# Attention products in two insertions a unit, four inner blocks at a time in the last layers, three chunks written out

## The edit

Three things are changed.

1. In a unit, TensorE's attention work stood after slots 0, 1, 5, 6 and 8. It now stands after slots 5 and 8 (and, in the first unit of a chunk, the transposed keys stay ahead of slot 1). The key-value product writes the bank `VAL` instead of `MISC`, so it waits for `g_ready`, and slot 7 waits for the state that VectorE makes of it. The queries and keys of the next unit are transposed in the insertion after slot 8, the keys into the bank `FAR`. ScalarE takes the keys in slot 0, VectorE makes the next state in slot 6.
2. In the last layers four hidden blocks are followed by four projections, where it was two and two. Two more sets of buffers (`q_full`, `q_hi`, `q_lo`) lie over the tiles of `x`, and the results are taken at the fourth block.
3. The loop over chunks 2, 3 and 4 is written out on the sync, TensorE, ScalarE and VectorE queues.

```diff
+        q_full = late.put("q_full", [P, 2, TOK])        # and q_hi, q_lo
+        QUAD = 4
+        def squares(f):
+            k = f % QUAD
+            return [x[:, k % 2, :] for x in ((g_full, g_hi, g_lo) if k < 2 else (q_full, q_hi, q_lo))]
...
             def pair_levels(n):
-                for l in (6, 5, 4):
-                    pair_level(l)
-                at_least(pe, sup.sem, sup.after(n - 1, 3))
-                for l in (2, 3):
+                for l in reversed(LEVELS):
...
-            def attention(c, g, slot):
+            def attention(c, m, g, slot):
                 n = c * G + g
                 if slot == 1 and g == 0:
                     pe.wait_ge(xlo_ready, c * KC)
-                if slot == 0 and g > 0:
-                    transpose_block(rf, tr_rf, TR, [(blk.sem, blk_after(n, "rF3")), (kh_ready, n)])
-                    at_least(pe, y_ready, n)
+                    transpose_block(kg, tr_kg, TR, [(blk.sem, blk_after(n, "kG0")), (td_ready, n + 1)])
+                elif slot == 5:
+                    pe.wait_ge(g_ready, m * F1 + FPU * g + 2)
+                    key_value(n - 1, (g - 1) % 2, VAL)
+                    pair_levels(n)
+                    transpose_keys(n)
+                elif slot == 8 and g == G - 1:
+                    ...
+                    attend(n, c, g)
+                elif slot == 8:
+                    transpose_block(rf, tr_rf, TR, [(blk.sem, blk_after(n + 1, "rF3")), (kh_ready, n + 1)])
+                    pe.wait_ge(near.sem, near.after(n, 12))
                     nc.tensor.transpose(psum[0:HD, MISC, TB_COLS], tb[:, :, :], ident[:, :]).then_inc(tr_tb, 1)
-                elif slot == 1:
-                    transpose_block(kg, tr_kg, TR, [(blk.sem, blk_after(n, "kG0")), (td_ready, n + 1)])
-                    key_value(n - 1, (g - 1) % 2)
-                elif slot == 5:
-                    pair_levels(n)
-                elif slot == 6:
-                    transpose_keys(n)
-                elif slot == 8:
-                    ...
                     attend(n, c, g)
+                    transpose_block(kg, tr_kg, FAR, [(blk.sem, blk_after(n + 1, "kG0"))])
...
+                        if slot == 7:
+                            pe.wait_ge(sup.sem, sup.after(c * G + g - 1, 3))
                         feed(m, FPU * g + slot // 3, slot % 3)
...
-            with pe.Fori(2, NC - 1) as c:
+            for c in range(2, NC - 1):
...
-                for f in range(0, F2, 2):
+                for f0 in range(0, F2, QUAD):
+                    for f in range(f0, f0 + QUAD):
+                        hidden(t, f, parity)
+                    for f in range(f0, f0 + QUAD):
+                        if f0 > 0:
+                            project(t, f - QUAD, first_tile)
...
                 if slot == 0:                            # ScalarE
                     take_rf(n, TR)
+                    act.wait_ge(y_done, n)
                     take_totals(n, MISC)
+                    take_kg(n, FAR)
                 elif slot == 1:
-                    take_kg(n, TR)
...
                     next_level(n, 6)                     # VectorE, slot 4
-                    next_state(n - 1, (g - 1) % G)
                 elif slot == 5:
...
                 elif slot == 6:
+                    next_state(n - 1, (g - 1) % G, VAL)
                     result_in_blocks(dve, tt, n, c, g, 1)
```

More of the change, by code:

```diff
@@ L113, in build_program @@
         rd_early = Region(common.at - 4 * TOK).put("rd_early", [HD, B, C])
+        late = Region(x_at)
+        q_full = late.put("q_full", [P, 2, TOK])
+        q_hi = late.put("q_hi", [P, 2, TOK], F32R)
+        q_lo = late.put("q_lo", [P, 2, TOK], F32R)
+        assert late.at <= common.at
         g_full = common.put("g_full", [P, 2, TOK])
@@ L515, in _ @@
             store_x2(0)
-            with sp.Fori(2, NC - 1) as c:
+            for c in range(2, NC - 1):
                 window(c, 0)
@@ L735, in attention @@
                     pe.wait_ge(xlo_ready, c * KC)
-                if slot == 0 and g > 0:
-                    transpose_block(rf, tr_rf, TR, [(blk.sem, blk_after(n, "rF3")), (kh_ready, n)])
-                    at_least(pe, y_ready, n)
-                    nc.tensor.transpose(psum[0:HD, MISC, TB_COLS], tb[:, :, :], ident[:, :]).then_inc(tr_tb, 1)
-                elif slot == 1:
-                    transpose_block(kg, tr_kg, TR, [(blk.sem, blk_after(n, "kG0")), (td_ready, n + 1)])
-                    key_value(n - 1, (g - 1) % 2)
-                elif slot == 5:
-                    pair_levels(n)
-                elif slot == 6:
-                    transpose_keys(n)
-                elif slot == 8:
[L751 to L755, removed]
+                    transpose_block(kg, tr_kg, TR, [(blk.sem, blk_after(n, "kG0")), (td_ready, n + 1)])
[5 more added lines that the diff above has]
+                elif slot == 8 and g == G - 1:
+                    pe.wait_ge(kh_ready, n + 1)
+                    pe.wait_ge(ysm.sem, ysm.after(n, 7))
+                    pe.wait_ge(y_ready, n)
+                    transpose_x(c, 0)
+                    attend(n, c, g)
+                elif slot == 8:
+                    transpose_block(rf, tr_rf, TR, [(blk.sem, blk_after(n + 1, "rF3")), (kh_ready, n + 1)])
+                    pe.wait_ge(near.sem, near.after(n, 12))
+                    nc.tensor.transpose(psum[0:HD, MISC, TB_COLS], tb[:, :, :], ident[:, :]).then_inc(tr_tb, 1)
                     attend(n, c, g)
+                    transpose_block(kg, tr_kg, FAR, [(blk.sem, blk_after(n + 1, "kG0"))])
             def transpose_next(n, tb_bank):
@@ L865, in chunk @@
                         if first:
-                            attention(c, g, slot)
+                            attention(c, m, g, slot)
+                        if slot == 7:
+                            pe.wait_ge(sup.sem, sup.after(c * G + g - 1, 3))
                         feed(m, FPU * g + slot // 3, slot % 3)
                         if not first:
-                            attention(c, g, slot)
+                            attention(c, m, g, slot)
                 transpose_rest(c, last)
@@ L906, in project @@
                 pe.wait_ge(qlo_ready, t * F2 + f + 1)
+                _, s_hi, s_lo = squares(f)
                 for j in range(J):
@@ L912, in project @@
                     cols = slice(j * P, (j + 1) * P)
-                    last = three(psum[:, j, 0:DM], g_hi[:, f % 2, cols], g_lo[:, f % 2, cols],
+                    last = three(psum[:, j, 0:DM], s_hi[:, cols], s_lo[:, cols],
                                  w4_hi[:, f, :], w4_lo[:, f, :], f == 0, f == F2 - 1)
@@ L920, in tile @@
             def tile(t, parity, first_tile=False):
-                for f in range(0, F2, 2):
[L922 to L931, removed]
+                for f0 in range(0, F2, QUAD):
+                    for f in range(f0, f0 + QUAD):
+                        hidden(t, f, parity)
+                        if first_tile and f == 0:
+                            down(NC - 1, F1 - 1)
+                    for f in range(f0, f0 + QUAD):
+                        if f0 > 0:
+                            project(t, f - QUAD, first_tile)
+                        elif not first_tile:
+                            project(t - 1, F2 + f - QUAD, False)
             tile(0, 0, first_tile=True)
@@ L937, in _ @@
                 tile(t2 * 2 + 1, 1)
-            project(NC - 1, F2 - 2, False)
-            project(NC - 1, F2 - 1, False, at_end=True)
+            for f in range(F2 - QUAD, F2):
+                project(NC - 1, f, False, at_end=f == F2 - 1)
         @block.scalar
@@ L1170, in _ @@
             chunk(1, 0, first=True)
-            with act.Fori(2, NC - 1) as c:
+            for c in range(2, NC - 1):
                 chunk(c, c - 1)
@@ L1191, in tile @@
                     F = t * F2 + f
-                    if f == 1 and not first_tile:
+                    s_full, s_hi, _ = squares(f)
+                    if f == QUAD and not first_tile:
                         take_result(t - 1)
                     act.wait_ge(h_done, F + 1)
-                    at_least(act, qlo_ready, F - 1 if f > 0 else F)
+                    at_least(act, qlo_ready, F + 1 - QUAD if f >= QUAD else t * F2)
                     if first_tile and f < 2:
                         act.wait_ge(down_done, NC * F1 - 1 + f)
-                    nc.scalar.activation(g_full[:, f % 2, :], psum[:, h_bank(f), :], ACT.Relu).then_inc(relu_ready, 1)
+                    nc.scalar.activation(s_full, psum[:, h_bank(f), :], ACT.Relu).then_inc(relu_ready, 1)
                     act.wait_ge(q_ready, F + 1)
-                    at_least(act, out_done, F - 1 if f > 0 else F)
-                    split_hi(g_hi[:, f % 2, :], g_full[:, f % 2, :], qhi_ready)
+                    if f >= QUAD:
+                        act.wait_ge(out_done, F + 1 - QUAD)
+                    elif not first_tile:
```

(13 more changed lines are left out.)

## What the kernel has to compute

```python
for t in range(S):                                   # linear attention with decay, state of 48x48 a head
    y[t]  = r[t] @ (state + (u * k[t]) outer v[t])
    state = w[t][:, None] * state + k[t] outer v[t]
x = y as (3072, 384)
x = (sigmoid(x @ w_gate) * (x @ w_val)) @ w_out      # first layers, inner width 1536
h = relu(x @ w_in); out = (h * h) @ w2_out           # last layers, inner width 2048
```

## The kernel as it stood

| what | value |
|---|---|
| median time (lowest to highest) | 1065.53 us (1064.57 to 1066.27) |
| profiled execution: its time / its span | 1064.42 us / 1062.9 us |
| TensorE busy | 1033.9 us, 97% of the span |
| VectorE busy / ScalarE busy | 653.7 us, 61% / 505.6 us, 48% |
| granted TensorE clock, whole span | 0.997 of full speed |
| TensorE busy in 200 to 290, 290 to 380 us | 89.39 of 90, 88.84 of 90 |
| TensorE busy in 700 to 800, 800 to 900, 900 to 1000 us | 99.89, 99.99, 99.98 of 100 |
| chain that ended last, by engine | TensorE 79%, VectorE 11%, ScalarE 6%, issue 3% |

### One profiled run, no edit

One profiled execution on the slowest core, in us unless ns is written; L12 is line 12 of the kernel. 1 busy time (PEld: TensorE's weight loads), 2 busy tenths in 40 slices (PEclk: granted clock), 3 DMA queues, 4 the chain that ended last, 5 costly groups with the idle time before them and its releaser, 6 DMA issues.

```text
span 1062.9 us, 25961 instructions
## 1 busy us (share of the span) xinstructions
PE 1033.9 (97%) x10320; PEld 890.9 (84%) x10320; DVE 653.7 (61%) x1711; ACT 505.6 (48%) x1134; POOL 6.8 (1%) x34
## 2 busy tenths in 40 slices
PE   7889999999999999999999999999999999999998
PEld 6777778788878878888888888999989999999897
DVE  7999987888788878887876344333324333343333
ACT  6776666556555555556555434332323323233222
POOL 2000000000000000000000000000000000000000
PEclk9999999999999999999999999999999999999999
DMA  6641102111211121121200610101001010010000
GB/s 179 196 136 39 39 17 68 39 39 39 70 39 42 48 59 49 50 54 60 48 17 2 228 69 25 35 1 60 1 1 60 1 60 1 1 59 0 30 0 30
DMA packets 65699, 52.91 MB, mean 50 GB/s; under 512 B 29233, under 2 KB 58033, under 8 KB 65585
## 3 DMA queue, kind: packets, MB, share of 16 engines
q1 hardware_dynamic: 65152, 51.04, 16.4%
q10 hardware_dynamic: 432, 0.30, 0.1%
HBM read 41.88 MB, written 9.44 MB: 48 GB/s over the span
## 4 chain that ended last, share of the span: by engine, by line
PE 79%; DVE 11%; ACT 6%; issue 3%; DVEq 0%; POOL 0%; ACTq 0%; POOLq 0%
PE psum L786 24%; PE psum L788 23%; PE psum L787 23%; ACT rz L974 3%; PE psum L618 2%; DVE rd L1315 1%; PE psum L610 1%; PE psum L694 1%; DVE w_lo L1471 1%; PE psum L699 1%; DVE g_lo L1471 1%; PE psum L728 1%; PE psum L767 1%; DVE state L1386 1%; PE psum L771 1%
## 5 line engine op out<-in xcount | busy, mean ns | idle before, releaser
L949 ACT CAST g_hi<-g_full 128x512 fp32r<-128x512 f32 x168 | 104.2, 620 | 361.6 <-PE psum L788 207.2
L1471 DVE TENSOR_TENSOR g_lo<-g_full,g_hi 128x512 fp32r<-128x512 f32 x168 | 115.8, 689 | 220.4 <-ACT g_hi L949 220.4
L786 PE MATMUL psum<-x_hi,w_hi 128*128 128x512 f32 x432 | 177.4, 411 | 2.3 <-issue 1.3
L788 PE MATMUL psum<-x_hi,w_lo 128*128 128x512 f32 x432 | 169.6, 393 | 0.0
L787 PE MATMUL psum<-x_lo,w_hi 128*128 128x512 f32 x432 | 169.2, 392 | 0.0
L788 PE MATMUL psum<-w_hi,g_lo 128*128 128x384 f32 x384 | 128.9, 336 | 0.0
L786 PE MATMUL psum<-w_hi,g_hi 128*128 128x384 f32 x384 | 128.8, 335 | 0.0
L787 PE MATMUL psum<-w_lo,g_hi 128*128 128x384 f32 x384 | 128.6, 335 | 0.0
L974 ACT ACTIVATE rz<-rd,head_mask 96x256 f32<-96x256 f32 x220 | 100.0, 503 | 21.6 <-DVE rd L1315 21.2
L786 PEld LDWEIGHTS psum<-x_hi,w_hi 128*128 128x128 f32 x432 | 81.5, 189 | 19.8 <-issue 2.1
L1536 DVE SCALAR_TENSOR_TENSOR g_full<-psum,g_full 128x512 f32<-128x512 f32 x96 | 65.9, 687 | 52.1 <-ACT g_full L1198 52.1
(11 more groups left out here) (139 smaller groups left out, 1792.5 us busy)
## 6 DMA issues: line engine op xcount, KB each, us to landing
w_raw<-in_moe_w_out SPq DMA_DIRECT2D x7, 768.0 KB, 7.7
vt<-in_v SPq DMA_DIRECT2D x48, 96.0 KB
vn<-in_v SPq DMA_DIRECT2D x48, 96.0 KB, 2.6
x_scratch<-x_out SPq DMA_DIRECT2D x18, 256.0 KB, 2.3
x_in<-x_scratch SPq DMA_DIRECT2D x6, 768.0 KB, 4.7
out_y<-o_sb SPq DMA_DIRECT2D x5, 768.0 KB, 4.0
rt<-in_r SPq DMA_DIRECT2D x39, 96.0 KB
kt<-in_k SPq DMA_DIRECT2D x39, 96.0 KB
```

The lines of the kernel that those rows point to most:

```text
L786: mm(o, a_hi, b_hi, start=first, stop=False, skip_group_check=True)
L788: return mm(o, a_lo, b_hi, start=False, stop=last, skip_group_check=True)
L949: return nc.scalar.copy(hi, src).then_inc(ready, 1)
L1471: return tt(lo, src, hi.bitcast(F32), SUB).then_inc(ready, 1)
```

## Forecast, written ahead of the run

TensorE was taken to bound the kernel: 1065.5 us less 14.5 saved (9.5 insertions, 3 idle time, 2 last layers) plus 8 for the new wait gives 1059 us, 8 times in 10 between 1046 and 1069.

## Measured

New time over old: 1.0235, so slower.

The changed kernel took 1089.29 us (median of 4 runs, 1088.51 to 1093.58), beside 1065.05 us for the kernel before on the same chip: ratio 1.0235, 95% interval 1.0206 to 1.0264. It is slower by about 24 us. The profiled execution was the slowest of the four (1093.58 us, span 1091.9 us), so its trace holds some 4 us more than the median.

A forecast was written before the change was run, and what follows sets the result against it.

The forecast's parts named there:

- TensorE bounds the kernel: Wherever the change acts, TensorE is busy 88.95 of 90 us, 99.9 of 100 in the last layers; only its sequence or waits count.
- the size of the wait: After slot 5 TensorE newly waits for VectorE's gate product: 0.4 us a unit, 8 us over 20 units.
- The strongest way to the other side: Up to slot 5 VectorE's level chain sets the pace; wait 1.0 us in each of 20 units, 1071 us; slower given 0.20.
- An insertion was priced at 0.19 us: Each change from large to small products and back costs about 0.19 us; 50 fewer over five chunks save 9.5 us.
- The idle time of 1.05 us in 90: TensorE idle in 430 to 520 us, some 0.28 us a unit, 5.7 us over 20 units; 3 us to be gained.
- The last layers were to bring 2 us: Changes between hidden blocks and projections fall from 48 to 24; no gap shows there, 2 us allowed.
- The loop: Its edges go, which with earlier transposed keys was to shrink TensorE's idle time, 3 us for both together.

## Looking back

### Why the prediction was wrong

The main cause of the 24 us is a new wait on TensorE. The key-value product of a unit moved behind slot 5 and into the bank from which VectorE's gate product reads, so TensorE must wait for that product, and VectorE comes to it only after the last level of the queries and keys. TensorE idled 28.0 us in 20 units for it. With nothing but the gate product put ahead of that level and of the state's decay in VectorE's queue, all else changed as in the diff, the kernel took 1056.95 us, 32 us less than the changed kernel and 9 us less than the kernel before. With the key-value product put back behind slot 1 in its old bank, and the state update that follows it put back too, it took 1058.13 us.

Point by point:

- TensorE bounds the kernel, so only its sequence and its waits count. Right: the two kernels in which the wait is gone or mostly gone are faster than before, and the last layers stayed full.
- The step that failed is the size of the wait, taken as 0.4 us a unit, 8 us in all, on the ground that the earlier transposed keys let the level chain start sooner. TensorE idled 1.4 us a unit on average (28.0 / 20). In most units of chunks 2 to 5 it was 0.6 to 1.0 us of idle time, and one such unit was 0.84 us longer for it (24.83 us against 23.99 for the same unit with the gate product first). In the first unit of these chunks it was 2.8 to 3.0 us, and in the first three units of chunk 1, 2.5 to 3.2 us. A first unit gains nothing from earlier keys, since its keys are still transposed ahead of slot 1. In the first unit of the last chunk three parts account for the 2.8 us: the level chain had already held TensorE up by 0.9 us in the kernel before; TensorE now reaches the end of slot 5 0.7 us sooner after the keys are transposed, as the key-value product has left slot 1; and about 1.3 us pass from the last copy of the level keys until level 6 and the gate product are done and TensorE goes on. The rows read for the prediction came from a unit that is not the first of its chunk, and one price was put on all.
- The strongest way to the other side was named: the level chain paces the insertion and the wait takes 1.0 us in each of 20 units, 1071 us. The mechanism was right, its price was too small by the first units, and it lacked the second part. The level chain did set the pace in the first units: with the gate product first 1.3 to 1.6 us of waiting was left there in chunks 2 to 5, and with the key-value product back behind slot 1 TensorE waited 0.9 to 1.2 us there for the level keys.
- That second part is the clock. Behind several of the long waits the granted clock fell to half, 1.2 GHz in place of 2.4 (mean 0.50 over 420 to 425 us), which the prediction did not think of. Products put into the wait of the first unit of a chunk, their results unused, kept the clock at 1.00 there and brought 6.5 us back with the wait left as it was. The Trainium skill, page "TensorE: Matmul & The Clock Gate", section "HAM oscillation — how this bites in real kernels", says that a TensorE left waiting may go on at the low clock, and puts the loss at half the time spent there. The low clock behind the wait in the first unit of chunk 4 lasted 6.8 us (419.8 to 426.6 us), which by that rule would have cost an estimated 3.4 us. The unit took 32.40 us, and 29.69 us with the waiting time filled, 2.7 us less. So the trace agrees that the clock is low behind a wait, but the measured loss is smaller than half of the time.
- An insertion was priced at 0.19 us, 9.5 us for 50 of them, from the steps on either side of the pair products. That holds for those products, but not for all: in the same unit the transposes of the keys, followed by the key-value product, started 0.23 us after the last large product, without a gap. Merged groups also keep gaps among themselves: with the gate product first the pair products started 0.77 us after the key-value product, where in the kernel before a large product had started 0.62 us after it. What an insertion costs is not settled. With the gate product first, three insertions fewer made a unit 0.34 us shorter than in the loop of the kernel before (23.96 us on average against 24.30), 0.11 us each. But chunk 5 of the kernel before, which stands outside its loop, took 24.51 us for such a unit, and with the gate product first 23.91 us, which makes 0.20 us each; a wait of the weight loads for the state update, which went as well, is a part of that. So 50 insertions brought between 5.5 and 10 us.
- The idle time of 1.05 us in 90 was spread over the units, 0.28 us each, of which 3 us in all were to be gained. But 0.90 us of it was a single wait for the level keys, in the first unit of the last chunk of the kernel before:

```profile
497.27 2.06 PE L618 MATMUL psum<-rz,ks 96*32 96x128 f32 x128 [0.90 <-ACT ks L981]
```

  So the other units of that stretch had next to none to give, and this wait pointed to the kind of unit in which the new one would be longest.
- The last layers were to bring 2 us: 1.6 us, right. The loop: written out together with the change to the last layers, and with the attention left alone, it gave 1064.73 us, 0.9992 of before, so it neither paid nor cost anything to speak of.

So the gains came as forecast in kind: with only VectorE's order put right the kernel is 8.6 us faster than the kernel before. The order cost the other 33 us (24.2 + 8.6). Of these, 17.4 us are idle time that went (28.0 less 10.6); some 3 us more are there because a wait lengthens a unit by 0.2 us more than its idle time (0.84 us for 0.63); and about 6.5 us go with the clock in the first units. The remaining 6 us or so are not traced to one place; low clock behind the later waits of chunk 1, which the filling products did not touch, is likely a part. The idle times come from single profiled executions, that of the changed kernel about 4 us longer than the median.

### What to carry to other kernels

When a product is moved to a bank that another engine still reads, look at where that read stands in the other engine's queue and not only at how long it takes: one line moved ahead of a longer chain was worth 32 us here. Price a new wait in each kind of unit, the first of a chunk above all, since the one with least slack sets most of the bill. A wait on TensorE can cost more than its length when the granted clock falls behind it, so read the clock by windows behind each long wait.

### What the runs showed that was not expected

- The clock did not fall behind every long wait: of four first units with waits of 2.77 to 3.00 us, three were followed by half clock and one (2.79 us) was not. What decides that was not tried.
- Written out, a unit of the unchanged attention took 24.51 us, in the loop 24.30 us; the edges of the loop gave it back. Chunk 5 of the kernel before, outside its loop, has the same 24.51 us. In the written-out kernel TensorE's weight loads wait for the state update ahead of pair levels 2 and 3 in 19 units, 5.5 us in all, and in the kernel before in 10 units, 2.5 us; why they do so less in the loop stays open.
